# Another order around the first group's burst, and raw weight loads issued two units on

### Which function is being tuned?

```python
scores = scale * np.matmul(q, k.transpose(0, 1, 3, 2))          # (4, 8, 576, 576)
kth = np.partition(scores, -32, axis=-1)[..., -32:-31]
scores = np.where(scores >= kth, scores, -1e9)
attn = softmax(scores); x = attn @ v                            # -> (4, 576, 512)
# first MLP
u = x + np.real(np.fft.fft(np.fft.fft(x, axis=1), axis=2))
un = (u - mean(u)) / np.sqrt(var(u) + 1e-6)
x = u + np.maximum(un @ w_ch1, 0.0) @ w_ch2                     # 512 -> 2048 -> 512
# second MLP
xn = (x - mean(x)) / np.sqrt(var(x) + 1e-6) * g_ln
out = x + np.maximum(xn @ w_ch1b, 0.0) @ w_ch2b
```

### Which lines change?

The row transposes of the first group (`un_T`) move from the head of the burst to between slot 39's scores and its values, into two other banks of `Big`, and their evictions (`un_out`) move with them. The weight highs of the first units move from slot 38 and the burst's first unit to between the Fourier pieces' evictions. The exponentials of tiles 40 and 41 move from before unit 0 to after unit 1, those of 42 and 43 from after unit 3 to after unit 5. The scores of tiles 44 and 45 (and their evictions) move from slots 40 and 41 into the burst, after units 4 and 5. On VectorE the statistics of the next chunks (`own_stats(0, 1)`) move ahead of the first lows. On the SyncE queue raw tile `n + 2` is asked for in round `n`, between that round's two low loads, where raw tile `n` stood at the head of the round.

```diff
--- before.py
+++ after.py
@@ -48,6 +48,7 @@
 NUNITS = GROUPS * KF
 SEAM = NT + 1
 FIRST = NT + 3
+SCORED = {4: FIRST + 1, 5: FIRST + 2}
 DOUBLE = (86, 92, 98, 104, 110, 121, 126, 132, 138)
 
 
@@ -315,8 +316,8 @@
 
         def turned(t):
 
-            if 0 < t < SIZE[0]:
-                return Ac[:, t, :].rearrange("p (k t) -> p k t", k=KD)
+            if t < SIZE[0]:
+                return Ac[:, 2 - t, :].rearrange("p (k t) -> p k t", k=KD)
             return Tp[:, 0:512].rearrange("p (k t) -> p k t", k=KD)
 
         def low(sems, n):
@@ -427,17 +428,23 @@
                         load_ahead(m)
             for r in range(WRING):
                 sp.wait_ge(s_wst[r], 16 * len(range(r, 2 * KF, WRING)))
+            def load_raw(n):
+                if n >= WFS:
+                    sp.wait_ge(s_w2h, n - WFS + 1)
+                sp.dma_start(raw(n), w_raw[tile_index(n)]).then_inc(s_wraw[raw_buffer(n)], 16)
+
+            for n in range(WFS - 1):
+                load_raw(n)
             for n in range(UP):
                 while pair < B * NHP and n >= WRING and slot_of(n) >= TPP * (pair - 1) + 3:
                     load_pair(pair)
                     pair += 1
                 r = n % WRING
-                if n >= WFS:
-                    sp.wait_ge(s_w2h, n - WFS + 1)
-                sp.dma_start(raw(n), w_raw[tile_index(n)]).then_inc(s_wraw[raw_buffer(n)], 16)
                 if n >= WRING:
                     sp.wait_ge(s_h_ps, n - WRING + 1)
                 sp.dma_start(wr[:, r, 0, 1, :].bitcast(f32), w_low[tile_index(n), :, 0, :]).then_inc(s_w1in[r], 16)
+                if n + WFS - 1 < UP:
+                    load_raw(n + WFS - 1)
                 if n >= WRING:
                     sp.wait_ge(s_m2, n - WRING + 1)
                 sp.dma_start(wr[:, r, 1, 1, :].bitcast(f32), w_low[tile_index(n), :, 1, :]).then_inc(s_w2in[r], 16)
@@ -769,8 +776,8 @@
                     pe.wait_ge(s_ung, SETS[k][0] + j + 1)
                 if p > 0:
                     pe.wait_ge(s_unT_sb, t)
-                s = turn_slot(t)
-                pe.wait_ge(s_pT_sb, min(s + 1, TILES))
+                if p > 0:
+                    pe.wait_ge(s_pT_sb, min(turn_slot(t) + 1, TILES))
                 for kd in range(KD):
                     last = nc.tensor.transpose(turned(t)[:, kd, :], un[:, j, kd * P:(kd + 1) * P], ident[:, :])
                 last.then_inc(s_unT_ps, 1)
@@ -794,10 +801,13 @@
                     if turns_at(s - 1):
                         pe.wait_ge(s_unT_sb, last_turn(s))
                     probs_T(s)
-                    if s + RING < KEPT:
+                    if s + RING < KEPT and s not in SCORED.values():
                         if last_piece(s) > last_piece(s - 1) > 0 or last_piece(s) == PIECES and s == SEAM + 1:
                             pe.wait_ge(s_pc_sb, last_piece(s))
                         scores(s + RING)
+                if s == START[0]:
+                    for t in turns_at(s):
+                        un_T(t)
                 if s != START[0]:
                     for n in units:
                         if n not in second_at(s):
@@ -824,12 +834,12 @@
                     for b, i in pieces:
                         dft_piece(b, i)
                 if s == START[0]:
-                    for t in turns_at(s):
-                        un_T(t)
                     for n in units:
                         mlp1(n)
                         if n > 0:
                             mlp2(n - 1)
+                        if n in SCORED:
+                            scores(SCORED[n] + RING)
 
         @block.scalar
         def _(act):
@@ -986,10 +996,14 @@
                 pieces = [(b, i) for b in range(B) for i in range(PIECES) if piece_slot(b, i) == s]
                 if s < TILES:
                     probs_out(s)
+                    if s == START[0]:
+                        for t in turns_at(s):
+                            un_out(t)
                     if 0 <= s - 2 < AHEAD:
                         scores_aside(s - 2)
                     if s + RING < KEPT:
-                        scores_out(s + RING)
+                        if s not in SCORED.values():
+                            scores_out(s + RING)
                     elif s % 2 == 0 and s + RING < TILES:
                         scores_in((s + RING) // 2)
                     if s % 2 == 0 and s < 2 * KF:
@@ -1031,26 +1045,30 @@
                     highs(n)
                 if s % 2 == 1 and s + 1 < 2 * KF:
                     weights_high(s + 1)
-                if s == START[0] - 1:
-                    high_1(0)
-                    high_2(0)
-                    high_1(1)
                 if s == SEAM:
                     exps(s + 1)
                     exps(s + 2)
                     for b, i in pieces:
                         piece_out(b, i)
+                        if i == 0:
+                            high_1(0)
+                        if i == 1:
+                            high_2(0)
+                            high_1(1)
+                        if i == 2:
+                            high_2(1)
+                        if i == 3:
+                            high_1(2)
                 if s == START[0]:
-                    for t in turns_at(s):
-                        un_out(t)
-                    exps(s + 1)
-                    exps(s + 2)
                     for n in units_at(s):
                         relu_out(n)
-                        highs(n)
-                        if n == BURST // 2:
-                            exps(s + 3)
-                            exps(s + 4)
+                        if n > 0:
+                            highs(n)
+                        if n in (1, 5):
+                            exps(s + n // 2 + 1)
+                            exps(s + n // 2 + 2)
+                        if n in SCORED:
+                            scores_out(SCORED[n] + RING)
                 for n in units_at(s):
                     if UP <= n + 2 < NUNITS:
                         w1_high(n + 2)
@@ -1244,9 +1262,9 @@
                     combine(0, 1)
                     for j in range(SIZE[0]):
                         normalise(0, j)
+                    own_stats(0, 1)
                     for j in range(SIZE[0]):
                         first_low(j)
-                    own_stats(0, 1)
                     combined(0, 2)
                 for b in (1, 2):
                     if n == NT // 2 * (b + 1):
```

### Where does the old version spend its time?

How to read it: one execution, slowest core, us unless ns; L and a number is a source line. 1 busy time by engine, 2 the same in 40 slices (tenths; PEclk the granted TensorE clock), 3 DMA queues, 4 the chain that set the end, 5 groups by cost and what they waited for, 6 DMA issues and landing times.

```text
span 1434.8 us, 22757 instructions
## 1 busy us (share of the span) xinstructions
PE 1280.9 (89%) x7944; PEld 1044.2 (73%) x7944; DVE 1137.8 (79%) x2305; ACT 776.8 (54%) x1489; POOL 348.3 (24%) x305
## 2 busy tenths in 40 slices
PE   5777878799898799889988989999999999999999
PEld 3444544677677678777876778878688999989898
DVE  8999999789999998899889889965475455555544
ACT  4776663567677455564654556653444444344442
POOL 3433320112122241131233322231103020121210
PEclk7998899999999899999999999999999999999999
DMA  7899992456557655676665466663144343333342
GB/s 253 301 337 340 319 335 70 155 196 205 193 179 248 221 193 178 250 245 223 228 230 215 159 226 233 228 208 133 59 162 147 119 153 118 128 122 118 118 154 81
DMA packets 116530, 279.05 MB, mean 194 GB/s; under 512 B 29633, under 2 KB 29634, under 8 KB 116418
## 3 DMA queue, kind: packets, MB, share of 16 engines
q1 hardware_dynamic: 104658, 230.40, 47.3%
q10 hardware_dynamic: 10368, 42.47, 7.8%
q0 software_dynamic: 1392, 4.73, 1.1%
HBM read 234.30 MB, written 42.73 MB: 193 GB/s over the span
## 4 chain that ended last, share of the span: by engine, by line
PE 57%; DVE 29%; DMA 5%; issue 4%; ACT 2%; SPq 1%; POOL 1%; ACTq 0%; DVEq 0%
PE Big L717 23%; PE Big L700 15%; DVE top L1074 12%; DVE wk L1086 11%; PE Sp L700 7%; DMA wf<-in_weights 5%; DVE ex L1093 3%; PE Tp L648 2%; PE Tp L671 2%; PE Sp L744 2%; PE Sp L756 1%; PE Tp L665 1%; PE Tp L775 1%; PE Sp L606 1%; DVE nmx L1081 1%
## 5 line engine op out<-in xcount | busy, mean ns | idle before, releaser
L717 PE MATMUL Big<-wr,hh 128*128 128x512 f32 x1152 | 365.7, 399 | 0.0
L700 PE MATMUL Big<-uh,wr 128*128 128x384 f32 (+1 forms) x1376 | 316.7, 320 | 18.2 <-ACT hh L936 16.7
L1074 DVE MAX8 top<-wk 128x8 f32<-128x576 f32 x432 | 304.5, 746 | 0.0
L700 PEld LDWEIGHTS Big<-uh,wr 128*128 128x128 f32 x1376 | 233.7, 193 | 38.1 <-issue 30.3
L717 PEld LDWEIGHTS Big<-wr,hh 128*128 128x128 f32 x1152 | 220.6, 191 | 42.5
L717 PE MATMUL Big<-wr,hl 128*128 128x512 f32 x576 | 240.1, 417 | 5.3 <-DVE wr L1225 4.8
L482 POOL TENSOR_TENSOR hl<-hf,hh 128x256 fp32r<-128x256 f32 (+1 forms) x120 | 104.6, 871 | 502.1 <-ACT hh L936 502.0
L700 PE MATMUL Big<-ul,wr 128*128 128x384 f32 (+1 forms) x688 | 214.9, 312 | 0.0
L1086 DVE MATCH_REPLACE8 wk<-top,wk 128x576 f32<-128x576 f32 x288 | 211.6, 742 | 0.0
L648 PE MATMUL Tp<-ident,ex 128*128 128x128 f32 x720 | 120.0, 292 | 68.2 <-DVE ex L1093 54.2
L648 PEld LDWEIGHTS Tp<-ident,ex 128*128 128x128 f32 x720 | 88.2, 148 | 111.2 <-issue 66.0
(11 more groups left out here) (134 smaller groups left out, 1869.7 us busy)
## 6 DMA issues: line engine op xcount, KB each, us to landing
wf<-in_weights SPq DMA_DIRECT2D x204, 512.0 KB, 4.1
wr<-w_low SPq DMA_DIRECT2D x240, 256.0 KB, 4.2
sc<-in_weights SPq DMA_DIRECT2D x52, 512.0 KB, 3.2
sc<-sc_ahead ACTq DMA_DIRECT2D x36, 576.0 KB, 5.6
w_low<-wr SPq DMA_DIRECT2D x32, 512.0 KB, 6.4
sc_ahead<-U ACTq DMA_DIRECT2D x18, 576.0 KB, 5.4
sc_ahead<-un ACTq DMA_DIRECT2D x9, 576.0 KB, 3.6
sc_ahead<-yb ACTq DMA_DIRECT2D x9, 576.0 KB, 6.6
```

The lines of the kernel that those rows point to most:

```text
L700: last = nc.tensor.matmul(hidden(n), a[:, kd * P:(kd + 1) * P], x[:, kd, 0:P * SIZE[p]], start=(kd == 0 and j == 0), stop=(kd == KD - 1 an ...
L717: last = nc.tensor.matmul(Ac[:, j, :], a[:, n % 2, j * P:(j + 1) * P], w, start=(f == 0 and m == 0), stop=(f == KF - 1 and m == 2))
L1074: nc.vector.max(top[:, s % RING, r, :], src).then_inc(s_top, 1)
```

### What were the times without the change?

| what | value |
|---|---|
| time, median of 3 runs | 1442.15 us (1435.09 to 1444.38) |
| the profiled execution | 1436.72 us, span 1434.8 us |
| TensorE matmul (PE) busy | 1280.9 us, 89% |
| VectorE (DVE) busy | 1137.8 us, 79% |
| ScalarE (ACT) busy | 776.8 us, 54% |
| chain that ended last | PE 57%, DVE 29%, DMA 5%, issue 4% |
| `wf<-in_weights` loads | 512 KB each, median 4.1 us from issue to landing |

### Faster or slower?

New time over old: 0.9779, so faster.

| | before | after |
|---|---|---|
| time, median | 1440.68 us (1435.09 to 1444.38, 6 runs) | 1409.73 us (1407.00 to 1411.07, 6 runs) |
| profiled execution / span | 1436.72 / 1434.8 us | 1408.24 / 1406.3 us |
| chain: PE, DVE, DMA | 57%, 29%, 5% | 57%, 35%, 0% |

The ratio is 0.9779 with a 95% interval of 0.9761 to 0.9797: the kernel is 2.2% faster, some 31 us. The spans of the two profiled executions differ by 28.5 us.

What follows compares the result with a forecast made beforehand. The prediction took VectorE and TensorE to bound the kernel in turns where the change acts. It summed 9 us at the burst and 3 and 10 us from earlier raw loads to 22 us: 1420 us, 1404 to 1435 in 8 of 10 cases.

Steps and rivals of the forecast that it cites:

- 9 us at the burst: First burst: shorter waits of VectorE and TensorE were counted as 9 us of gain.
- 3 us of load waits before 600 us: Before 600 us, where VectorE is nearly full: earlier raw loads were counted as 3 us of gain.
- 10 us of load waits behind it: After 600 us: earlier raw loads were to win 10 of TensorE's 31 idle us.
- The reason given: Raw loads would come about one slot (5 us) earlier, so most of ScalarE's waits for them should vanish.
- The 62 us of ScalarE's waits: All 39 waits for raw loads sum to 62.1 us, costing the end only where TensorE or VectorE stands behind.
- VectorE's 14 us of waits: At the burst: not all can be kept, since TensorE supplies the scores of tiles 46 and 47 and gains 8 to 10.
- where 3 and 5 had been counted: TensorE at the burst: start 3 us earlier, and 5 of its 6.8 us wait for rectified rows gone.
- low loads held back in the queue: Part of the slower case: earlier raw loads hold back the low loads behind them; that case gives 1448 us.
- The scores inside the burst: Scores of tiles 44 and 45 moved into the burst: nearly all of VectorE's 9.5 us wait comes back.
- The transposes and the exponentials: At the burst: about 4.5 of VectorE's 5.5 us wait for transposed rows, 5 of TensorE's 6.8 for rectified rows, should go.
- The strongest way to slower: Burst evictions of tiles 44 and 45 wait for masks, hold ScalarE; low loads are held back: 1448 us; over 1% slower 0.03.

### Why the prediction held, and where its sum was wrong

The change makes the kernel faster mainly because the raw weight tiles are asked for earlier, and besides because TensorE and VectorE hardly stand still any more at the first burst. With only the raw loads issued two units on, the kernel before fell from 1441.4 to 1423.6 us; with everything but that, to 1431.2; with both it took 1409.7 (ratio 0.9779, interval 0.9761 to 0.9797).

A slot is the program's turn for one attention tile, and the lead at a slot, below, is how much earlier TensorE starts on that tile's probabilities than in the kernel before, read from one profiled execution of each kernel. A raw tile is a unit's float32 weights, and its weight highs are their parts rounded by ScalarE.

**The forecast of 1420 us (1404 to 1435), a gain of 22 us in three terms.** Direction and range held; the gain was 31 us. The terms were 9 us at the burst, 3 us of load waits before 600 us, and 10 us of load waits behind it. Of the 9 us that the sum fell short, the loads account for 5 (13 forecast, 17.9 alone) and the burst for 1 (9 forecast, 10.3 alone); the other 3 come only with both, and lie within the intervals of the two runs.

**The loads behind slot 84: 10 us forecast. This is the term that was too small.** With the loads alone the lead over the kernel before grows from 3.3 us at slot 84 to 17.8 at slot 143, by 14.5; in the kernel after from 15.1 to 27.6, by 12.5. TensorE's idle time in this stretch fell from 36.7 us to 24.9 and 24.4, so the loads took 12 us of standing still away in both. The 2 us between the two go with the granted clock: the same matmuls took 370.0 us with the loads alone and 372.5 after, with 13.7 and 20.5 us at the lower clock. The reason given, that a raw tile comes a slot earlier, held: it had been asked for 5.1 us before its use for a load that took 4.4, and after 11.1 us before. ScalarE's 60.8 us of waits for it between 300 and 960 us went, and with them TensorE's waits for the evictions that stand behind them on ScalarE (14.1 us to 1.6 between 290 and 1080 us). The 62 us of ScalarE's waits were never the price: the forecast said so, and took 10 of TensorE's 31 idle us between 600 and 1000 us for the loads' without a row that told which part was theirs. Without the new loads 30.2 us of the 31.4 stayed, with them alone 22.2, with both 16.6.

**The loads before that: 3 us forecast, 3.2 measured** at slot 80 with the loads alone, and 6.3 on top of the rest (8.7 to 15.0). In this stretch VectorE is nearly full (3.4 us idle in 98 between 322 and 420 us), and a TensorE that gets its weights earlier soon waits for VectorE.

**The burst: 9 us forecast, 8.7 to 9.1 measured at slot 80 without the new loads, and 10.3 in the time;** on top of the loads 11.8 at slot 80 and 13.9 in the time. The size was near, in part by luck. VectorE's 14 us of waits were said not to be kept whole, since TensorE gains only 8 to 10 us. TensorE's gain at the end of the burst was indeed 9.6 us, but two terms of it that the forecast left out cancel: the slow unit described next gave 2.3 us, and the two sets of scores that moved into the burst took 2.2. The rest is a start 3.6 us earlier and 6.0 us less of waiting for rectified rows, where 3 and 5 had been counted. With the new loads 15.0 us of VectorE's lead were kept up to slot 80.

- *The clock.* In the kernel before TensorE stood 4.9 us for unit 0's rectified rows, behind the exponentials, and then ran the next unit slowly. The windows of the kernel before (PE busy behind the length, granted clock third from the end):

```profile
265.00:271.00 6.00, 5.71 (x22) 5.16 (x23) 6.00 (x14) 2.88 (x7) 1.47 (x2) 0.54 0.00 0
```

  and of after:

```profile
265.00:271.00 6.00, 6.00 (x39) 4.60 (x38) 5.97 (x15) 3.95 (x9) 1.48 (x2) 1.00 0.95 331
```

  22 matmuls in 6 us at a granted clock of 0.54 (nearly all of it at the level of 1.2 GHz), 39 at 1.00 (2.4 GHz). The granted clock fell at 263.7 us, while TensorE stood still, and was back at 270.6, where unit 2 begins. Unit 1 with unit 0's second layer took 5.4 us before (265.3 to 270.7) and 3.1 after (257.6 to 260.6): the wait cost 2.3 us more than its own length. The Trainium skill, "TensorE: Matmul & The Clock Gate", section "What's actually happening", says that the throttled state is the default and that activity releases it; the trace agrees.

- *The weight highs.* The forecast gave them no time. With them alone put back the kernel took 1417.0 us, and lost 6.6 of its 15.0 us of lead at slot 80, more than with any other part of the burst. ScalarE's rounding of a weight tile frees the buffer for which the SyncE queue waits, and behind that request stand the q, k and v loads of a head pair and the low tile of unit 3; TensorE then stood 3.7 us for the low tile, which landed 0.1 us ahead of its matmul. With those head pair loads asked for first the stall was gone and the lead at slot 80 was 14.0 us; the time, 1411.6 us, is on another chip and its ratio to the kernel before no better, so this rests on the traces. The kernel before had no such stall, since there the low tile was asked for ahead of that raw tile and landed 10 us ahead of its use: the new load order puts it behind, and the early highs undo that. The prediction named low loads held back in the queue only as a way to a slower kernel.

**The scores inside the burst: 9.5 us of VectorE's wait were put down to them, and nearly all of it counted as gain.** This reading failed. With the scores back in slots 40 and 41 the kernel took 1409.4 us, as fast as the kernel after. The wait named the scores truly, but the scores were late because the burst was long. Once it ends 10 us earlier, 2.6 us of the wait are left, and 1.6 us of lead at slot 80.

**The transposes and the exponentials: 4.5 and 5 us of waits were taken for gains.** Put back alone they brought back waits of 4.2 and 3.4 us, cost 2.0 and 3.6 us of lead at slot 80, and took 1410.7 and 1411.8 us, hardly to be told from the kernel after. With these two, the scores and the statistics all as before (loads and highs new) the kernel took 1419.0 us, 9 more, and had lost 9.1 us at slot 80, where the single losses sum to 7.2. So the parts mostly add, and single times with a spread of 4 us are too blunt to show parts of 2.

**The strongest way to slower (1448 us, ScalarE held by the evictions of tiles 44 and 45) didn't happen**: between 240 and 300 us no wait of ScalarE for a mask is left in the rows, and 0.8 us for scores. That the order of the queue can turn this kernel slower is true, though: with a raw tile asked for behind its own round's first low load it took some 1474 us, since the loads landed in 5.7 us for 4.6 and were asked for 0.6 us later, and ScalarE waited 154 us for them.

What stays open: what decides how often the clock falls behind slot 84 (10.2 to 23.9 us of that stretch ran at the lower level in the kernels that took 1441 us or less and do the same work there), and the 3 us of the 31 that the two halves don't sum to.

### What carries over to other kernels?

A wait row names what came last, not what moving that instruction brings: ask first whether the producer was late for a reason that another part of the change removes, and test parts both singly and together. In a DMA queue whose requests go out in order, list what stands behind each buffer release; an early release may pay for a load that has nothing to do with it. A load that is asked for about its own landing time before its use (5.1 and 4.4 us here) is the place for one more step of lead, and one step was enough. When parts are worth 2 us each, compare when a given slot starts in the traces, and look at idle time and granted clock of the stretch apart: the same matmuls behind slot 84 took between 368.6 and 374.2 us in the kernels that took 1441 us or less.

### What did the runs show of the hardware?

The landing time of a 512 KB load grew with the loads of its queue that were still on their way when it was asked for: medians of 3.4 us with 1.2 of them, 4.4 with 2.0, 4.6 with 2.1, 5.3 with 2.9, 5.7 with 3.0. Being right behind a 256 KB load doesn't decide it, since those of 4.4 us are so too. The Trainium skill, "DMA: Bandwidth & Descriptors", section "Issuing engines are not separate DMA queues", says that all transfers run on the same 16 DMA engines and interleave; these medians agree with it. The last step, 1.1 us of landing with a request 0.6 us later, turned 1431 us into some 1474, and one short stand-still of TensorE, 4.9 us long, cost 2.3 us more in the unit behind it by the granted clock.
